# RWKV-style attention with two MoE stages: heads regrouped into pairs, scores and state product as 64x64 tiles over two banks

## What was changed

The order of the heads makes pairs (6, 0), (7, 1), (2, 4), (3, 5) instead of neighbours. The scores of one head contract over its own 48 rows (0 to 47 or 64 to 111) instead of over 112 rows with the other head's rows zero; with 64 tokens of keys at a time each is a tile of 64x64, and the head in the lower rows writes one bank, that in the upper rows another. So `kd` has no zero half, and VectorE prepares it by one operation of 112 rows instead of two of 64. The product with the state is split in the same way: `T` no longer is a 112x112 block matrix with zero corners but two 48x48 blocks, one below the other, and the product is four matmuls of 48 rows in place of four of 112; it now comes ahead of the scores times v. The state's addition is in two VectorE operations instead of four. Scores and y of a slot lie in the same two banks, with waits to match (VectorE's copy of the scores waits for y of the slot before, the scores for y taken out two slots before). The loop over batches on TensorE is written out.

```diff
-HEADS = (6, 7, 0, 1, 2, 3, 4, 5)
-NEW = DUO * C
+HEADS = (6, 0, 7, 1, 2, 4, 3, 5)
+YAT = DUO * C
+NEW = YAT + C
+HALVES = (slice(0, D), slice(HB, R))
+SIDES = (slice(0, HB), slice(HB, R))
...
-        kd = sb(att, "kd", [P, 2, 2, DUO, C])
+        kd = sb(att, "kd", [P, 2, DUO, C])
...
-        A = sb(att, "A", [P, 2, DUO, 2, C])
-        T = sb(att, "T", [P, NPAIR, 2 * HB])
+        A = sb(att, "A", [P, 2, 2, DUO, C])
+        T = sb(att, "T", [P, NPAIR, HB])
...
-        h_b = [ctx.enter_context(nc.psum_tensor(f"h{n}_b", [P, 512], F32)) for n in range(3)]
-        y_b = [ctx.enter_context(nc.psum_tensor(f"y{n}_b", [P, 512], F32)) for n in range(3)]
-        s_b = ctx.enter_context(nc.psum_tensor("s_b", [P, 512], F32))
-        a_b = ctx.enter_context(nc.psum_tensor("a_b", [P, 512], F32))
-        G_b, V_b = (h_b[0], h_b[1]), (h_b[2], s_b)
-        FIRST_S, FIRST_A = (s_b, h_b[0], h_b[1]), (a_b, h_b[2], y_b[0])
+        def banks(name, n):
+            return ctx.enter_context(nc.psum_tensor(name, [P, n, 512], F32))
+
+        h01_b, h2y_b, y12_b, at_b = banks("h01_b", 2), banks("h2y_b", 2), banks("y12_b", 2), banks("at_b", 2)
+        h_b = (h01_b[:, 0], h01_b[:, 1], h2y_b[:, 0])
+        y_b = (h2y_b[:, 1], y12_b[:, 0], y12_b[:, 1])
+        G_b, V_b = (h_b[0], h_b[1]), (h_b[2], at_b[:, 0])
+        ms_b = at_b[:, 1]
+        FIRST = (at_b, h01_b, h2y_b)
...
-            nc.gpsimd.memset(kd[:], 0.0)
...
                 pe.wait_ge(k_prepped, q + 1)
                 wait(pe, masked, q - ring + 1)
+
+                wait(pe, y_evac, q if k == 0 else q - max(ring, 2) + 1)
                 for e in range(DUO):
-                    for half in range(2):
-                        at = (2 * e + half) * C
+                    for half, rows in enumerate(HALVES):
                         for u in (slice(0, HB), slice(HB, C)):
-                            last = nc.tensor.matmul(bank[u, at:at + C], kd[0:R, k % 2, half, e, u], rd[0:R, k % 3, e, :],
+                            last = nc.tensor.matmul(bank[u, half, e * C:(e + 1) * C], kd[rows, k % 2, e, u], rd[rows, k % 3, e, :],
                                                     start=True, stop=True)
                 last.then_inc(scores_ready, 1)
...
+                y = slice(YAT, YAT + C)
                 chunk_is_loaded(pe, i, par, j)
-                wait(pe, y_evac, q - ring + 1)
+                if ring > 1 or k + 1 == Q:
+                    wait(pe, y_evac, q - ring + 1)
                 if n > 0:
                     pe.wait_ge(state_ready, updates(i, n - 1, k))
                 if n < UPD:
                     pe.wait_ge(kn_scaled, UPD * i + n + 1)
                 pe.wait_ge(masked, q + 1)
-                for e in range(DUO):
-                    x, at = DUO * (k % DUOS) + e, e * C
-                    for half, out in ((0, slice(0, HB)), (1, slice(HB, R))):
-                        col = (2 * x + half) * D
-                        last = nc.tensor.matmul(bank[out, at:at + C], vbuf[:, j, col:col + out.stop - out.start],
-                                                A[:, k % 2, e, half, :], start=True, stop=(n == 0))
-                    if n > 0:
-                        for out in (slice(0, HB), slice(HB, R)):
-                            last = nc.tensor.matmul(bank[out, at:at + C], T[0:R, x, out], rd[0:R, k % 3, e, :],
-                                                    start=False, stop=True)
+                if n > 0:
+                    for half, rows in enumerate(HALVES):
+                        for e, out in enumerate(SIDES):
+                            nc.tensor.matmul(bank[out, half, y], T[rows, DUO * (k % DUOS) + e, 0:out.stop - out.start],
+                                             rd[rows, k % 3, e, :], start=True, stop=False)
+                for half in range(2):
+                    for e, out in enumerate(SIDES):
+                        col = (2 * (DUO * (k % DUOS) + e) + half) * D
+                        last = nc.tensor.matmul(bank[out, half, y], vbuf[:, j, col:col + out.stop - out.start],
+                                                A[:, k % 2, half, e, :], start=(n == 0), stop=True)
                 if n < UPD:
                     for e in range(DUO):
                         x, at = DUO * (k % DUOS) + e, NEW + e * D
-                        for half, out in ((0, slice(0, D)), (1, slice(HB, R))):
+                        for half, out in enumerate(SIDES):
                             col = (2 * x + half) * D
-                            last = nc.tensor.matmul(bank[out, at:at + D], kn[:, n % 2, x, out], vbuf[:, j, col:col + D],
+                            last = nc.tensor.matmul(bank[out, 1, at:at + D], kn[:, n % 2, x, out], vbuf[:, j, col:col + D],
                                                     start=True, stop=True)
                 last.then_inc(y_ready, 1)
...
-            with pe.Fori(0, B - 1) as i:
+            for i in range(B - 1):
                 group(2 * i + 1, 1, i + 1, 0)
                 group(2 * i + 2, 0, i + 1, 1)
...
+                    if k + 1 < Q:
+                        act.wait_ge(masked, number(i, par) * Q + k + 2)
+
+                y, to = slice(YAT, YAT + C), slice(j * C, (j + 1) * C)
+                if k % DUOS == 0:
+                    nc.scalar.copy(p3[0:R, j], bank[0:R, 0, y])
+                for rows in (slice(0, R),) if j < GC - 1 else HALVES:
+                    if k % DUOS == 0:
+                        last = nc.scalar.copy(xraw[rows, 0, to], bank[rows, 1, y])
+                    else:
+                        last = nc.scalar.copy(xraw[rows, 1:KC, to], bank[rows, :, y])
                 last.then_inc(y_evac, 1)
...
-                for half, rows in ((0, slice(0, HB)), (1, slice(HB, R))):
-                    last = nc.vector.tensor_tensor(kd[rows, k % 2, half], kbuf[rows, j, own, :], PK[rows, own, :],
-                                                   ALU.mult)
-                last.then_inc(k_prepped, 1)
-
-            def place_scores(i, par, k, bank):
+                nc.vector.tensor_tensor(kd[0:R, k % 2], kbuf[0:R, j, own, :], PK[0:R, own, :], ALU.mult).then_inc(k_prepped, 1)
+
+            def place_scores(i, par, k, bank, ring=1):
 
                 q = number(i, par) * Q + k
+                if ring == 1:
+                    dve.wait_ge(y_ready, q)
                 dve.wait_ge(scores_ready, q + 1)
                 dve.wait_ge(diag_ready, q + 1)
                 nc.vector.memset(carrier[:, k % 4:k % 4 + 1], 0.0)
-                nc.vector.copy_predicated(A[:, k % 2].rearrange("s e h t -> s (e h) t"),
-                                          mask[:, None].bitcast(U32).broadcast_to([P, 2 * DUO, C]),
-                                          bank[:, 0:2 * DUO * C].rearrange("s (x t) -> s x t", t=C)).then_inc(masked, 1)
+                nc.vector.copy_predicated(A[:, k % 2],
+                                          mask[:, None, None].bitcast(U32).broadcast_to([P, 2, DUO, C]),
+                                          bank[:, :, 0:DUO * C].rearrange("s h (e t) -> s h e t", t=C)).then_inc(masked, 1)
...
-                        for rows, col in ((slice(0, D), 0), (slice(HB, R), HB)):
-                            new, to = bank[rows, at:at + D], T[rows, x, col:col + D]
-                            if n == 0:
-                                last = nc.vector.tensor_copy(to, new)
-                            else:
-                                last = nc.vector.scalar_tensor_tensor(to, to, pw[rows, 7, x:x + 1], new, ALU.mult, ALU.add)
+                        new, to = bank[0:R, 1, at:at + D], T[0:R, x, 0:D]
+                        if n == 0:
+                            last = nc.vector.tensor_copy(to, new)
+                        else:
+                            last = nc.vector.scalar_tensor_tensor(to, to, pw[0:R, 7, x:x + 1], new, ALU.mult, ALU.add)
...
```

More of the change, by code:

```diff
@@ L467, in mean_square @@
                 pe.wait_ge(ss_lo, g + 1)
-                nc.tensor.matmul(a_b[:, 0:GT2], onesr[:], ssh[:], start=True, stop=False)
-                nc.tensor.matmul(a_b[:, 0:GT2], onesr[:], ssl[:], start=False, stop=True).then_inc(ms_ready, 1)
+                nc.tensor.matmul(ms_b[:, 0:GT2], onesr[:], ssh[:], start=True, stop=False)
+                nc.tensor.matmul(ms_b[:, 0:GT2], onesr[:], ssl[:], start=False, stop=True).then_inc(ms_ready, 1)
             def group(g, par, ai=None, apar=None, first=False):
@@ L474, in group @@
                 if ai is not None:
-                    scores(ai, apar, 0, s_b)
+                    scores(ai, apar, 0, at_b)
                 for f in range(F1):
@@ L486, in group @@
                             if slot + 1 < Q:
-                                scores(ai, apar, slot + 1, s_b)
-                            attend(ai, apar, slot, a_b)
+                                scores(ai, apar, slot + 1, at_b)
+                            attend(ai, apar, slot, at_b)
                             slot += 1
@@ L497, in _ @@
```

(30 more changed lines are left out.)

## The computation

```python
def attn(r, k, v, w, u):              # B 4, H 8, S 768, D 48
    for t in range(S):
        cur = einsum('bhd,bhe->bhde', u * k_t, v_t)
        y[:, :, t] = einsum('bhd,bhde->bhe', r_t, state + cur)
        state = w * state + einsum('bhd,bhe->bhde', k_t, v_t)
x = y as [3072 tokens, 384]
x = max(x @ w1, x @ w2, x @ w3) @ w_out            # d_ff 768
x = x / sqrt(mean(x * x) + 1e-6) * rms_g
out = (silu(x @ w_gate) * (x @ w_val)) @ w_out2    # d_ff 1536
```

## Where the time went without the edit

| | |
|---|---|
| median of 3 runs | 906.06 us (905.31 to 906.91) |
| the profiled execution, its own time | 905.7 us |
| its span in the trace | 904.0 us |
| TensorE matmuls busy | 862.5 us, 95% of the span, 5480 instructions |
| VectorE busy | 429.7 us, 48% |
| ScalarE busy | 318.1 us, 35% |
| GpSimd busy | 154.7 us, 17% |
| busy TensorE in the stretch 0 to 60 us | 32.4 us |
| busy TensorE in the stretch 60 to 400 us | 332.5 us |
| mean granted TensorE clock | 0.992 of full speed |

### One profiled run, no edit

How to read it: one execution, slowest core, us unless ns; L and a number is a source line. 1 busy time by engine, 2 the same in 40 slices (tenths; PEclk the granted TensorE clock), 3 DMA queues, 4 the chain that set the end, 5 groups by cost and what they waited for, 6 DMA issues and landing times.

```text
span 904.0 us, 14703 instructions
## 1 busy us (share of the span) xinstructions
PE 862.5 (95%) x5480; PEld 765.7 (85%) x5480; DVE 429.7 (48%) x793; ACT 318.1 (35%) x716; POOL 154.7 (17%) x149
## 2 busy tenths in 40 slices
PE   3589999999999999999999999999999999999998
PEld 2579998998999899999978888888888888888886
DVE  7867665655566475554532432342252252243221
ACT  2453433334243333424443532323323242333212
POOL 6442331322322232101223400000000000000000
PEclk9979999999999999999999999999999999999999
DMA  6262123132112213002222000000000000000000
GB/s 227 87 231 79 57 69 89 51 94 64 50 57 87 71 50 102 5 7 89 70 70 68 20 36 1 1 1 36 0 1 35 0 0 35 0 0 35 1 1 36
DMA packets 45162, 45.47 MB, mean 50 GB/s; under 512 B 3504, under 2 KB 39728, under 8 KB 45104
## 3 DMA queue, kind: packets, MB, share of 16 engines
q1 hardware_dynamic: 45104, 44.65, 15.8%
HBM read 38.74 MB, written 4.72 MB: 48 GB/s over the span
## 4 chain that ended last, share of the span: by engine, by line
PE 88%; DVE 6%; issue 2%; ACT 1%; DMA 1%; SPq 1%; POOL 1%; DVEq 0%; ACTq 0%; POOLq 0%
PE h_b L434 16%; PE h_b L436 15%; PE h_b L435 15%; PE y_b L434 8%; PE y_b L436 8%; PE y_b L435 8%; PE s_b L397 4%; PE s_b L436 3%; PE s_b L434 3%; PE s_b L435 3%; PE a_b L417 2%; DVE kd L805 2%; PE a_b L421 2%; PE a_b L428 1%; DMA knbuf<-in_k 1%
## 5 line engine op out<-in xcount | busy, mean ns | idle before, releaser
L434 PE MATMUL h_b<-xh,Wh 128*128 128x384 f32 (+1 forms) x594 | 214.1, 360 | 6.2 <-DVE xl L839 4.9
L436 PE MATMUL h_b<-xh,Wl 128*128 128x384 f32 (+1 forms) x594 | 208.4, 351 | 0.0
L435 PE MATMUL h_b<-xl,Wh 128*128 128x384 f32 (+1 forms) x594 | 208.3, 351 | 0.0
L434 PE MATMUL y_b<-hh,Wh 128*128 128x512 f32 (+1 forms) x360 | 132.2, 367 | 0.2 <-DVE hl L1014 0.2
L436 PE MATMUL y_b<-hh,Wl 128*128 128x512 f32 (+1 forms) x360 | 132.2, 367 | 0.0
L435 PE MATMUL y_b<-hl,Wh 128*128 128x512 f32 (+1 forms) x360 | 132.1, 367 | 0.0
L434 PEld LDWEIGHTS h_b<-xh,Wh 128*128 128x128 f32 x594 | 112.0, 189 | 18.0 <-issue 7.6
L435 PEld LDWEIGHTS h_b<-xl,Wh 128*128 128x128 f32 x594 | 112.2, 189 | 6.4
L436 PEld LDWEIGHTS h_b<-xh,Wl 128*128 128x128 f32 x594 | 112.1, 189 | 6.3
L741 ACT CAST hh<-hB 128x512 fp32r<-128x512 f32 x72 | 44.8, 622 | 163.0 <-DVE hB L1009 160.9
L1009 DVE TENSOR_TENSOR hB<-h_b,hA 128x512 f32<-128x512 f32 x36 | 24.9, 692 | 137.5 <-PE h_b L436 137.5
(11 more groups left out here) (123 smaller groups left out, 1184.4 us busy)
## 6 DMA issues: line engine op xcount, KB each, us to landing
kbuf<-in_kT SPq DMA_DIRECT2D x24, 256.0 KB, 3.5
rbuf<-in_rT SPq DMA_DIRECT2D x24, 256.0 KB, 3.5
rnbuf<-in_r SPq DMA_DIRECT2D x24, 192.0 KB, 2.5
knbuf<-in_k SPq DMA_DIRECT2D x24, 192.0 KB, 2.9
vbuf<-in_v SPq DMA_DIRECT2D x24, 192.0 KB, 3.6
x<-in_wA SPq DMA_DIRECT2D x6, 768.0 KB, 6.6
out_t<-xraw SPq DMA_DIRECT2D x5, 768.0 KB, 3.7
wst<-in_gv SPq DMA_DIRECT2D x6, 384.0 KB, 3.2
```

The lines of the kernel that those rows point to most:

```text
L434: nc.tensor.matmul(bank[:, 0:n], hi, xhi, start=first, stop=False)
L435: nc.tensor.matmul(bank[:, 0:n], hi, xlo, start=False, stop=False)
L436: return nc.tensor.matmul(bank[:, 0:n], lo, xhi, start=False, stop=last)
```

## On the chip

The edit saved 4.2% of the run time.

| | before | after |
|---|---|---|
| median, measured side by side | 906.48 us (905.31 to 907.88, 4 runs) | 867.44 us (867.01 to 871.62, 4 runs) |
| ratio, with its 95% interval | | 0.958 (0.956 to 0.960) |
| the profiled execution: its own time, its span | 905.7, 904.0 us | 867.5, 865.8 us |
| TensorE busy | 862.5 us, 95% | 838.9 us, 97% |
| VectorE busy | 429.7 us, 48% | 361.6 us, 42% |

The account below looks back on a forecast made before the run. From 60 us to the last slot TensorE was taken to set the end, busy in 332.5 of 340 us. Slots 23, start 4 and loop 2 us gave 906 - 29 = 877, shaded to 878 us, range 868 to 891.

Parts of the forecast that it names:

- the mechanism forecast: TensorE's scores and state product: matmuls use half the rows each, so four tiles instead of two can run together.
- 23 us from shorter slots: Slots among MoE matmuls, after 60 us: scores 17 us less in about 42 slots, state product 6.5 us less in 36.
- The scores' 0.4 us: Scores in a steady slot: 16 records fall from 0.92 us to between 0.46 and 0.56, 0.4 us less.
- the state product's 0.18 us: Product with the state in a steady slot: from 0.44 us to between 0.22 and 0.28, 0.18 us less.
- 4 us at the start: First 60 us, VectorE and TensorE alternating: shorter scores and half the key operations save 4 us, part hidden by loads and GpSimd.
- 2 us from the loop: TensorE's loop over batches: writing it out removes say 2 us of the 3.5 us waited at its turns.
- The new waits cost nothing: Scores waiting on y taken out, VectorE's copy on the earlier slot's y: no cost, slots being about 8.5 us apart.
- The way to 918 us: Row halves don't overlap, VectorE's later copy holds TensorE 0.3 us in 42 slots, start unimproved: about 918 us; slower: chance 0.04.

## Afterwards

### Why the prediction was right in its direction and short in its size

The time was forecast as 878 us, 868 to 891, and came out at 867.4, half a microsecond under the range.

**The main cause.** TensorE's float32 matmuls over one half of the rows run together with those over the other half. The scores of a slot (one of 48 pieces of the recurrence, 42 of them set between MoE matmuls) went from 0.92 to 0.49 us; with all of them put on the lower half, same shapes and same number, they took 0.9 us again and the kernel 891.0 us instead of 867.4, 16.1 us of it in the stretch of the slots. That was the mechanism forecast, and it carries the part of the gain that is the slots' own. The other large part is VectorE's: preparing the keys in one operation of 112 rows instead of two of 64. Split again, with every matmul left as it was, the kernel took 881.4 us.

**"23 us from shorter slots"**, most of them from scores 0.4 us shorter in 42 slots, was too much: 16.7 us came from them (the stretch between the third and the last scores among the MoE matmuls shrank by 22.8 us, of which 6.0 us were waits). The scores' 0.4 us and the state product's 0.18 us, taken from the pace of records, were about right by themselves (0.43 us; 0.22 us by its 8.28 us per slot when put back). What the sum left out is the border between tilings: a gap of about 0.1 us inside a slot between matmuls over 64-row tiles and those over all rows, 0.04 us more for the scores times v and 0.04 us more for the addition. Where a slot begins, nothing is added: from the start of the last MoE matmul to that of the scores it is 0.27 us in both kernels. So a slot with the state won 0.46 us and not 0.58, and one without it only 0.22 (8.09 to 7.87 us). The Trainium skill, in "TensorEngine Tiling (Array Packing)", Key Properties, says that a change of the tiling mode drains TensorE. The traces agree: with the scores over 112 rows again there is such a gap on both sides of the state product and a slot takes 8.64 us, more than the 8.53 us of the kernel before.

**"4 us at the start"**, for a preparation of the keys with half the operations, was the worst term: up to the third scores behind the first MoE matmul it was 14.8 us. On the chain of waits the next DMA issues began at 31.42 instead of 42.91 us, 11.5 us earlier, the second of these scores came 13.5 us earlier (47.94 instead of 61.45) and the third 14.8 us. The term was sized by the duration of operations, as if half the operations were half the time. But VectorE's key operation and GpSimd's tensor operations don't run side by side. The same operation takes 0.40 us with GpSimd idle and 3.65 us in this place of the changed kernel's trace (VectorE's timeline, then GpSimd's):

```profile
29.91 0.41 DVE L816 TENSOR_TENSOR kd<-kbuf,PK 112x256 f32<-112x256 f32 x1
30.24 0.43 DVE L842 SCALAR_TENSOR_TENSOR T<-T,pw,h_b 112x48 f32<-112x48 f32 x2
30.59 0.68 DVE L886 TENSOR_TENSOR Wl<-x,Wh 128x512 fp32r<-128x512 f32 x1
31.19 3.65 DVE L816 TENSOR_TENSOR kd<-kbuf,PK 112x256 f32<-112x256 f32 x1
```

```profile
29.00 1.00 POOL L316 TENSOR_TENSOR kn<-knbuf,PKn 128x384 f32<-128x384 f32 x1
30.59 3.97 POOL L355 TENSOR_TENSOR Wl<-x,Wh 128x1536 fp32r<-128x1536 f32 x1 [0.58 <-ACT Wh L706]
34.53 0.90 POOL L342 TENSOR_TENSOR rd<-rbuf,PR 112x256 f32<-112x256 f32 x1
```

The operation of 31.19 us ends at 34.84, behind GpSimd's at 34.56. The one before it, at 29.91, on which the state, y and then the loads of the next chunks depend, got through before GpSimd's long operation began. In the kernel before, the two operations in its place took 3.97 us from 37.06 on, beside GpSimd's long operation from 37.34 to 40.76. At 44.30 us of the changed kernel one operation took 2.60 us; the pair in its place took 5.76 us before (below, in this order), and 5.06 us with only the keys split again:

```profile
44.30 2.60 DVE L816 TENSOR_TENSOR kd<-kbuf,PK 112x256 f32<-112x256 f32 x1 [0.47 <-DMA vbuf<-in_v]
55.59 5.76 DVE L805 TENSOR_TENSOR kd<-kbuf,PK 64x256 f32<-64x256 f32 x2
```

An operation that meets one of GpSimd's waits it out, so two can wait twice. The Trainium skill, in "SBUF — State Buffer", Who interferes with whom, says that a VectorE operation with two SBUF inputs contends with a GpSimd operation that reads SBUF, for a pair of ports that it calls an exclusive lock. The traces agree, with the times just given.

A part of these 14.8 us hangs on a tenth of a microsecond, and this is argued from traces, not isolated by a run. When only the order of the scores' matmuls was changed, the slots' stretch stayed (307.1 against 306.4 us) but the third scores came at 61.4 us instead of 56.0: the key operation on the chain was issued at 30.69 us, behind GpSimd's long one from 30.49, and took 3.51 us. That kernel's four executions lie in two pairs, at 869.5 and 873.8 us. The changed kernel has three at 867.0 to 867.5 and one at 871.6. So about 4 us of the changed kernel's gain are there in most executions and not in all. The start parts of the kernels with something put back (10.2 us for the keys, 7.1 for the scores on one half, 5.7 for the state product) therefore overlap and can't be added; how the 14.8 us divide between TensorE's shorter matmuls and VectorE's shorter work stays open beyond the 10.2 us.

A piece of these late starts is TensorE's clock. With only the order of the scores changed, TensorE waited 1.68 us for the second scores, and then, as this view of 54 to 56 us shows (stretch, its length, TensorE busy, granted clock, DMA share, GB/s), worked at 0.50 of full speed, 1.2 GHz:

```profile
54.00:56.00 2.00, 2.00 (x7) 0.50 0.47 138
```

From the second to the third scores it took 9.63 us, against 8.05 us in the changed kernel, whose granted clock was 1.00 all through 48 to 60 us: 1.6 us. With the keys split again it was 9.60 us, with the scores on one half 10.06 us instead of the 8.50 us of its other slots, each with a granted clock of 0.50 on the way. So some 1.6 us of the 10.2 us, and of the 7.1 us, are the clock's, which fell after TensorE had waited. Earlier, behind stretches in which TensorE was idle, the granted clock was also 0.50 from about 43 to 56 us before and from about 35 to 41 us in the changed kernel; as the chain runs through loads and GpSimd there, no share of the 14.8 us is shown for it.

**"2 us from the loop"**, of TensorE's 3.5 us of waits at its turns, was too little. Written out in the kernel before, the loop alone gave 4 us (902.9 against 907.0), of which 3.5 us are these two waits. TensorE's waits in the stretch of the slots were 6.0 us, and all went: the other 2.6 us, at the starts of three groups, weren't in the sum. They belong to the keys: with two key operations they are back (3.3 us), with one they are absent, also with the state product over 112 rows or the scores on the lower rows.

**"The new waits cost nothing"**, because slots are 8.5 us apart, was right among the steady slots: between 50 and 380 us TensorE waits for nobody. In the start it was not. The new wait of the scores for y taken out, which ScalarE does at L627, held the second scores of the changed kernel for 0.44 us and those of the kernel with only the order changed for 1.68 us:

```profile
47.94 0.67 PE L403 MATMUL at_b<-rd,kd 48*64 48x128 f32 x16 [0.44 <-ACT xraw L627]
51.80 0.69 PE L403 MATMUL at_b<-rd,kd 48*64 48x128 f32 x16 [1.68 <-ACT xraw L627]
```

With the keys split again it was 1.68 us too, with the scores over 112 rows 3.58 us. So through this wait a late key operation reaches TensorE; no run has the change without it.

The way to 918 us, row halves that don't overlap, didn't come about.

The parts don't add up to the whole. With the scores over 112 rows and the keys in two operations again the kernel took 905.2 us, so the state product as tiles, the regrouping and the loop together were then worth 1.8 us against 907.0, though the loop alone is worth 4 and taking the state product back, with its four VectorE operations, cost 14. Each tiling's gain depends on which tiling stands beside it.

### What to carry to other kernels

Count the borders between tilings as well as the records: on a path of small matmuls each change between row tiles and full rows inside a slot cost about 0.1 us, and a small stretch turned into row tiles by itself gained nothing. Where VectorE and GpSimd both do tensor-tensor work, price VectorE's work by the number of operations times what GpSimd may be running, not by their durations, and keep long GpSimd operations away from short VectorE ones on the chain. A stage that starts a pipeline deserves its own sum: two fifths of this gain came from the first 71 of 904 us.

### What the runs showed of the hardware

- Order among tiles is free. With both matmuls of a tile directly behind each other, the 16 records took 0.49 us as with all four tiles in turn. Four records start within the first 0.1 us in either case, but only two where all scores lie on the lower rows. So with both matmuls of a tile in a row the first ones of the upper rows, fifth in the program, start ahead of the second ones of the lower rows. The Trainium skill, in "TensorE: Matmul & The Clock Gate", Part 3, says that matmuls start and end in program order; the starts of this trace differ from that. (The trace doesn't name a record's tile: this is worked out from the counts.) With the scores on the lower rows alone, too, two records of the state product, which comes later in the program, started at 165.60 us, before the last two of the scores at 165.70, which can be second records of matmuls already begun.
- A float32 matmul over 48 rows takes as long as one over 112: 0.9 us for 16 records in two tiles in either case.
- After a wait of 1.68 us at the start the granted clock of TensorE fell to 0.50 and cost 1.6 us up to the next scores.
- A VectorE operation of 0.40 us took up to 4.11 us beside GpSimd's, and went on only after GpSimd's had ended.
